# Low tail products of neighbouring first-layer tiles, side by side in the two row halves of TensorE

## The diff under test

The product of the low tail weights leaves the list of eight for all tiles but the first and the last of a block (or slot), and is done with 64 rows: low weights by high activations only; the product of low weights by low activations, which the 128-row form brought with it, is left out there. The products of the second tile of a step and of the first tile of the next step are issued one behind the other, the one in rows 0 to 63 into this step's bank, the other in rows 64 to 127 into the next step's bank, where it opens the sum. The high tail activations are copied into rows 64 to 127 of a new tile (`xT_d`, `yT_d`) by ScalarE. The waits for the next bank stand ahead of the pair, at the end of a step, where they stood at the start of the next. In a narrow slot the two fills form one pair. Declarations and one call are left out below.

```diff
--- before.py
+++ after.py
@@ -184,6 +184,7 @@
         xT_h = sb1("xT_h", [P, 2, 2, 256], F32R)
         xT_l = sb1("xT_l", [P, 2, 2, 256], F32R)
         xT_t = sb1("xT_t", [P, 2, 256], F32R)
+        xT_d = sb1("xT_d", [P, 256], F32R)
         x2s = sb1("x2s", [P, 2, DL])
         neg1 = sb1("neg1", [P, 1])
         half1 = sb1("half1", [P, 1])
@@ -275,6 +277,7 @@
         FILL0 = [sum(fills[:s]) for s in range(NS + 1)]
         HL0 = FILL0
         OUT0 = [sum(WIDTH[:s]) for s in range(NS + 1)]
+        YTAIL0 = [sum(3 if c == "P" else 1 for c in KINDS[:s]) for s in range(NS)]
         NARROW0 = [KINDS[:s].count("H") for s in range(NS + 1)]
 
         def gathers(s, half):
@@ -630,6 +633,9 @@
                 act.activation(xT_h[:, bass.ds(t % 2, 1), :, cols].rearrange("p a c t -> p (a c) t"), bank_num[:, 0:256].rearrange("p (c t) -> p c t", c=2), ACT.Copy).then_inc(sm["xh_ready"], 1)
                 act.activation(xT_t[0:TAIL, bass.ds(t % 2, 1), cols].rearrange("p a t -> p (a t)"), bank_num[0:TAIL, 256:384], ACT.Copy).then_inc(sm["xh_ready"], 1)
 
+            def x_tail(t):
+                act.activation(xT_d[64:64 + TAIL, :], xT_t[0:TAIL, bass.ds(t % 2, 1), :].rearrange("p a t -> p (a t)").bitcast(F32), ACT.Copy).then_inc(sm["xd_ready"], 1)
+
             def relu_part(t, p):
                 n = t * NP1 + p
                 act.wait_ge(sm["h_ready"], n + NP1 + 2)
@@ -679,10 +687,13 @@
                     relu_part(t, p)
                     if att and p == 7:
                         x_high(t + 1, 1)
+                        act.wait_ge(sm["xh_ready"], t * 4 + 8)
                     if p >= 1:
                         g_high(t, p - 1)
                     elif prev:
                         g_high(t - 1, NP1 - 1)
+                    if att and p == 7:
+                        x_tail(t + 1)
                     square_part(t, p)
                     if att and p in (1, 5):
                         exp_gate(t + 1, p // 4)
@@ -720,6 +731,8 @@
                 act.wait_ge(sm["y_ready"], s + 1)
                 act.activation(yT_h[:, :, 0:n], bank_s[:, :].rearrange("p (c t) -> p c t", c=2)[:, :, 0:n], ACT.Copy).then_inc(sm["yh_ready"], 1)
                 act.activation(yT_t[0:TAIL, 0:n], bank_num[0:TAIL, 0:n], ACT.Copy).then_inc(sm["yh_ready"], 1)
+                act.wait_ge(sm["yh_ready"], s * 2 + 2)
+                act.activation(yT_d[64:64 + TAIL, 0:n], yT_t[0:TAIL, 0:n].bitcast(F32), ACT.Copy).then_inc(sm["yd_ready"], 1)
 
             def h_high(s, p):
 
@@ -1225,17 +1238,32 @@
                 xl0, xl1 = (xT_l[:, turn, c, :].rearrange("p a t -> p (a t)") for c in range(2))
                 xt = xT_t[:, turn, :].rearrange("p a t -> p (a t)")
                 n = t * NP1 + p
+                xd = xT_d[64:64 + TAIL, :]
                 if p == 0:
                     pe.wait_ge(sm["xl_ready"], t * 4 + 5)
-                pe.wait_ge(sm["r_done"], n + 1)
-                pe.wait_ge(sm["u_done"], n + 1)
+                    pe.wait_ge(sm["r_done"], n + 1)
+                    pe.wait_ge(sm["u_done"], n + 1)
                 for i in range(2):
                     f = slice((2 * p + i) * P, (2 * p + i + 1) * P)
                     terms = [(wi_h[:, 0, f], xh0), (wi_h[:, 1, f], xh1), (wi_th[:, f], xt),
-                             (wi_l[:, 0, f], xh0), (wi_l[:, 1, f], xh1), (wi_tl[:, f], xt),
+                             (wi_l[:, 0, f], xh0), (wi_l[:, 1, f], xh1),
                              (wi_h[:, 0, f], xl0), (wi_h[:, 1, f], xl1)]
+                    opened, shared = i == 0 and p > 0, i == 1 and p < NP1 - 1
+                    if 2 * p + i in (0, NT1 - 1):
+                        terms.append((wi_tl[:, f], xt))
                     for a, (l, r) in enumerate(terms):
-                        mm = pe.matmul(bank_h[p % 2][:, i * 256:(i + 1) * 256], l, r, start=a == 0, stop=a == len(terms) - 1)
+                        mm = pe.matmul(bank_h[p % 2][:, i * 256:(i + 1) * 256], l, r, start=a == 0 and not opened, stop=a == len(terms) - 1 and not shared)
+                if p < NP1 - 1:
+
+                    after = slice((2 * p + 2) * P, (2 * p + 3) * P)
+                    if p == 0:
+                        pe.wait_ge(sm["xd_ready"], t + 1)
+                    else:
+                        pe.wait_ge(sm["xtail_done"], t * (NP1 - 1) + p)
+                    pe.wait_ge(sm["r_done"], n + 2)
+                    pe.wait_ge(sm["u_done"], n + 2)
+                    pe.matmul(bank_h[(p + 1) % 2][:, 0:256], wi_tl[64:64 + TAIL, after], xd, start=True, stop=False).then_inc(sm["xtail_done"], 1)
+                    mm = pe.matmul(bank_h[p % 2][:, 256:512], wi_tl[0:TAIL, f], xt[0:TAIL], start=False, stop=True)
                 mm.then_inc(sm["h_ready"], 1)
 
             def second(t, p):
@@ -1300,8 +1328,8 @@
 
             def body(t, prev, att):
                 for p in range(NP1):
-                    if not prev and p % 4 == 0:
-                        pe.wait_ge(sm["wi_lo"], p // 2 + 2)
+                    if not prev and p in (0, 3):
+                        pe.wait_ge(sm["wi_lo"], 4 if p else 2)
                     if not prev and p % 4 == 2:
                         pe.wait_ge(sm["wo_lo"], p // 4 + 1)
                     if not prev and p == 2:
@@ -1362,16 +1390,31 @@
                 i2 = s % 2
                 if p == 0:
                     pe.wait_ge(sm["yl_ready"], s * 2 + 2)
-                if p % 2 == 0:
-                    pe.wait_ge(sm["w1_lo"], s * 2 + p // 2 + 1)
-                bank_free(s, p)
+                    pe.wait_ge(sm["w1_lo"], s * 2 + 1)
+                    bank_free(s, p)
+                to, then = (bank_h[(FILL0[s] + p + d) % 2] for d in range(2))
                 for i in range(2):
                     f = slice((2 * p + i) * P, (2 * p + i + 1) * P)
                     terms = [(w1_h[i2][:, 0, f], yT_h[:, 0, :]), (w1_h[i2][:, 1, f], yT_h[:, 1, :]), (w1_h[i2][:, 2, f], yT_t[:, :]),
-                             (w1_l[i2][:, 0, f], yT_h[:, 0, :]), (w1_l[i2][:, 1, f], yT_h[:, 1, :]), (w1_l[i2][:, 2, f], yT_t[:, :]),
+                             (w1_l[i2][:, 0, f], yT_h[:, 0, :]), (w1_l[i2][:, 1, f], yT_h[:, 1, :]),
                              (w1_h[i2][:, 0, f], yT_l[:, 0, :]), (w1_h[i2][:, 1, f], yT_l[:, 1, :])]
+                    opened, shared = i == 0 and p > 0, i == 1 and p < 3
+                    if 2 * p + i in (0, NT2 - 1):
+                        terms.append((w1_l[i2][:, 2, f], yT_t[:, :]))
                     for a, (l, r) in enumerate(terms):
-                        mm = pe.matmul(bank_h[(FILL0[s] + p) % 2][:, i * 256:(i + 1) * 256], l, r, start=a == 0, stop=a == len(terms) - 1)
+                        mm = pe.matmul(to[:, i * 256:(i + 1) * 256], l, r, start=a == 0 and not opened, stop=a == len(terms) - 1 and not shared)
+                if p < 3:
+
+                    after = slice((2 * p + 2) * P, (2 * p + 3) * P)
+                    if p == 0:
+                        pe.wait_ge(sm["yd_ready"], s + 1)
+                    else:
+                        pe.wait_ge(sm["ytail_done"], YTAIL0[s] + p)
+                    if p == 1:
+                        pe.wait_ge(sm["w1_lo"], s * 2 + 2)
+                    bank_free(s, p + 1)
+                    mm = pe.matmul(to[:, 256:512], w1_l[i2][0:TAIL, 2, f], yT_t[0:TAIL, :], start=False, stop=True)
+                    pe.matmul(then[:, 0:256], w1_l[i2][64:64 + TAIL, 2, after], yT_d[64:64 + TAIL, :], start=True, stop=False).then_inc(sm["ytail_done"], 1)
                 mm.then_inc(sm["h2_ready"], 1)
 
             def first_narrow(s, half):
@@ -1379,13 +1422,21 @@
                 i2, f, c = s % 2, slice(512 * half, 512 * half + 512), slice(0, P)
                 if half == 0:
                     pe.wait_ge(sm["yl_ready"], s * 2 + 2)
-                pe.wait_ge(sm["w1_lo"], s * 2 + half + 1)
-                bank_free(s, half)
+                    pe.wait_ge(sm["w1_lo"], s * 2 + 1)
+                    bank_free(s, half)
+                to, then = (bank_h[(FILL0[s] + half + d) % 2] for d in range(2))
                 terms = [(yT_h[:, 0, c], w1_h[i2][:, 0, f]), (yT_h[:, 1, c], w1_h[i2][:, 1, f]), (yT_t[:, c], w1_h[i2][:, 2, f]),
-                         (yT_h[:, 0, c], w1_l[i2][:, 0, f]), (yT_h[:, 1, c], w1_l[i2][:, 1, f]), (yT_t[:, c], w1_l[i2][:, 2, f]),
+                         (yT_h[:, 0, c], w1_l[i2][:, 0, f]), (yT_h[:, 1, c], w1_l[i2][:, 1, f]),
                          (yT_l[:, 0, c], w1_h[i2][:, 0, f]), (yT_l[:, 1, c], w1_h[i2][:, 1, f])]
                 for a, (l, r) in enumerate(terms):
-                    mm = pe.matmul(bank_h[(FILL0[s] + half) % 2][:, :], l, r, start=a == 0, stop=a == len(terms) - 1)
+                    mm = pe.matmul(to[:, :], l, r, start=a == 0 and half == 0, stop=a == len(terms) - 1 and half == 1)
+                if half == 0:
+
+                    pe.wait_ge(sm["yd_ready"], s + 1)
+                    pe.wait_ge(sm["w1_lo"], s * 2 + 2)
```

(8 more changed lines are left out.)

## The computation

```python
h = x @ w_in                                  # 3072x320 @ 320x2048
g = np.where(h >= 1, h, np.where(h <= -1, 0.0, (h + 1) ** 2 / 4))
x2 = g @ w_out                                # 3072x2048 @ 2048x320
logits = x2 @ w_gate                          # 8 experts, argmax and softmax
...
h = np.maximum(xe @ w1[e], 0.0)               # 320 -> 1024, rows of expert e
ye = h @ w2[e]                                # 1024 -> 320
out[mask] = gate_w[mask, None] * ye
```

## Where the time went without the edit

| what | value |
|---|---|
| time, median of 3 runs | 841.44 us (839.86 to 843.38) |
| the profiled execution, own time | 841.28 us |
| its span in the trace | 839.5 us |
| TensorE matmul (PE) busy | 764.7 us, 91% |
| VectorE (DVE) busy | 590.1 us, 70% |
| ScalarE (ACT) busy | 423.9 us, 50% |
| GpSimd (POOL) busy | 313.3 us, 37% |
| share of the chain of waits by PE | 84% |
| of it first dense layer, L1238 | 22% |
| of it second dense layer, L1250 | 21% |
| of it first expert layer, wide L1374, narrow L1388 | 8%, 3% |

### Profiler output for the unedited kernel

One profiled execution on the slowest core, in us unless ns is written; L12 is line 12 of the kernel. 1 busy time (PEld: TensorE's weight loads), 2 busy tenths in 40 slices (PEclk: granted clock), 3 DMA queues, 4 the chain that ended last, 5 costly groups with the idle time before them and its releaser, 6 DMA issues.

```text
span 839.5 us, 17158 instructions
## 1 busy us (share of the span) xinstructions
PE 764.7 (91%) x5762; PEld 743.2 (89%) x5762; DVE 590.1 (70%) x986; ACT 423.9 (50%) x649; POOL 313.3 (37%) x296
## 2 busy tenths in 40 slices
PE   2888999999999999999999999616999999999994
PEld 1888999999999999999999999506998999999994
DVE  4555768788888888787878784536676777776750
ACT  3024445454554546464545455315666676676751
POOL 3342534544545344444443434332222333231111
PEclk9999999999999999999999999957999999999998
DMA  7942222333232223222222200058753344627200
GB/s 214 310 142 74 76 89 82 96 90 103 86 98 76 88 73 88 73 88 89 73 89 73 89 1 17 16 177 242 235 177 102 111 116 170 205 80 234 83 20 5
DMA packets 40274, 91.28 MB, mean 109 GB/s; under 512 B 6782, under 2 KB 24322, under 8 KB 38827
## 3 DMA queue, kind: packets, MB, share of 16 engines
q1 hardware_dynamic: 36346, 81.69, 31.4%
q0 software_dynamic: 3888, 9.08, 3.8%
HBM read 105.63 MB, written 9.33 MB: 137 GB/s over the span
## 4 chain that ended last, share of the span: by engine, by line
PE 84%; DVE 6%; DMA 3%; issue 3%; ACT 2%; SPq 0%; POOLq 0%; POOL 0%; DVEq 0%; ACTq 0%
PE bank L1238 22%; PE bank L1250 21%; PE bank L1426 13%; PE bank L1374 8%; PE bank L1193 5%; PE bank L1388 3%; PE bank L1184 3%; PE bank L1201 2%; DVE w_l L1039 2%; PE bank L1210 2%; ACT w_h L715 1%; PE bank L1266 1%; PE bank L1264 1%; PE bank L1265 1%; DMA tab<-slot_table,rowi 1%
## 5 line engine op out<-in xcount | busy, mean ns | idle before, releaser
L508 POOL TENSOR_TENSOR g_t<-u_t,r_t 128x512 f32<-128x512 f32 x96 | 135.9, 1416 | 259.0 <-ACT u_t L642 259.0
L637 ACT ACTIVATE r_t<-bank,neg 128x512 f32<-128x512 f32 x96 | 66.0, 688 | 188.1 <-PE bank L1238 188.1
L1250 PE MATMUL bank<-wo_h,g_h 128*128 128x328 f32 x384 | 127.3, 331 | 1.2 <-DVE g_l L927 1.2
L921 DVE TENSOR_SCALAR u_t<-bank 128x512 f32<-128x512 f32 x96 | 66.2, 689 | 82.2 <-ACT r_t L637 51.6
L1250 PE MATMUL bank<-wo_h,g_l 128*128 128x328 f32 x384 | 120.2, 313 | 0.0
L1250 PE MATMUL bank<-wo_l,g_h 128*128 128x328 f32 x384 | 120.1, 313 | 0.0
L574 POOL DMA_INDIRECT out_x<-ob,idx_tok x31 | 37.5, 1209 | 183.8 <-ACT ob L751 170.3
L642 ACT ACTIVATE u_t<-u_t,half 128x512 f32<-128x512 f32 x96 | 69.5, 724 | 39.5 <-DVE u_t L921 38.3
L857 DVE TENSOR_TENSOR_SCAN W<-W,cst 128x512 f32<-128x512 f32 x48 | 83.5, 1743 | 3.7 <-DMA W<-decays 3.7
L1238 PE MATMUL bank<-xT_h,wi_h 128*128 (+1 forms) x384 | 78.6, 287 | 1.6 <-issue 1.6
L1426 PE MATMUL bank<-w_h,h_h 128*128 128x320 f32 x248 | 78.1, 315 | 1.1 <-DVE h_l L1059 1.1
(11 more groups left out here) (211 smaller groups left out, 1934.5 us busy)
## 6 DMA issues: line engine op xcount, KB each, us to landing
raw<-in_w SPq DMA_DIRECT2D x12, 1280.0 KB
W<-decays SPq DMA_DIRECT2D x24, 512.0 KB, 5.1
raw<-in_w SPq DMA_DIRECT2D x12, 1024.0 KB
raw2n<-in_w SPq DMA_DIRECT2D x7, 1280.0 KB
raw1n<-in_w SPq DMA_DIRECT2D x7, 1024.0 KB
raw<-in_w SPq DMA_DIRECT2D x24, 256.0 KB
qG<-in_q SPq DMA_DIRECT2D x24, 180.0 KB
qT<-in_qt SPq DMA_DIRECT2D x48, 80.0 KB
```

The costliest lines, as they stand in the source:

```text
L508: pool.tensor_tensor(g_t[p % 2][:, :], u_t[p % 2][:, :], r_t[p % 2][:, :], ALU.add).then_inc(sm["g_done"], 1)
L637: act.activation(r_t[p % 2][:, :], bank_h[p % 2][:, :], ACT.Relu, bias=neg1[:, 0:1]).then_inc(sm["r_done"], 1)
L921: dve.tensor_scalar(u_t[p % 2][:, :], bank_h[p % 2][:, :], 1.0, -1.0, ALU.min, ALU.max).then_inc(sm["u_done"], 1)
L1250: mm = pe.matmul(bank_acc[tt][:, 0:DL], l[p % 4][:, c], r[:, f, :], start=f == 0 and a == 0, stop=f == NT1 - 1 and a == 2)
```

## On the chip

Change in run time: +1.9%.

The changed kernel takes 857.07 us (median of 4 runs, 856.83 to 860.63), the kernel before 841.06 us beside it: the ratio is 1.0186 (95% interval 1.0169 to 1.0203), 16.0 us slower. I had forecast 832 us.

What follows compares the result with a forecast made beforehand. TensorE was taken to bound the kernel where the change acts. Savings of 6 us in the dense stage, 2 us in wide and 1 us in narrow expert slots, about 9 us, gave 832 us, range 824 to 844.

Steps and rivals of the forecast that it cites:

- TensorE bounds the dense stage: Dense stage: TensorE is busy 99.99 of 100 us at full clock, so shortening its stream shortens the kernel.
- The two halves work side by side: Pairs of half-row products: the two row halves overlap, but not for nothing, judged from sixteen score products in 1.09 us.
- A pair costs 0.15 to 0.20 us: Pairs in the dense stage: with part of the pauses each saves about 0.07 us, 84 pairs 6 us.
- the way to the other side: Every pair pays both pauses, 0.34 against 0.24 us: 120 pairs add 12 us, 853 us; slower by over 0.5%: chance 0.12.
- the 0.14 us per pair of score products: Score products in the row halves: sixteen take 1.09 us, 0.068 us each or 0.14 us a pair.
- The earlier wait for the next bank: Dense stage: the earlier bank wait should cost nothing, for ScalarE waits for TensorE (158.4 us), not the other way round.
- ScalarE's copies are off the path: ScalarE's extra copies of the high tail activations: off the path, with no cost counted in the sum.
- The expert stage has slack of its own: Expert stage: TensorE already waits 7.8 us for VectorE's low parts; saving counted 2 us for wide slots, 1 us for narrow.

## Review

### Why the prediction was wrong

The main cause: each time TensorE's stream passes from 128-row to 64-row products and back it pauses, and a pair is too short to pay for that. The low tail products of two tiles, which took 0.24 us as full products, take 0.40 to 0.51 us as a pair among full products. A single low tail product of 64 rows put into the kernel before at 96 places, with no pair, no moved wait and no second bank, added 20.1 us (862.3 against 842.2 us). The changed kernel with 128 rows in the very same place took 846.8 us instead of 857.1. I had forecast 6 us less for the dense stage and 3 us less for the expert stage; they grew by 10.8 and 3.7 us.

- **TensorE bounds the dense stage, so its stream is the time: right but for one point.** Its records filled 99.99 of 100 us, and its steps grew by 0.83 us in each of ten blocks, 8.3 of the 10.8 us; most of the rest is the last block, in which no scores shelter a pair. The point is the product of scores and decays in step 2: before and after the change it starts 0.22 us behind VectorE's write of WS, whatever TensorE saved ahead of it.
- **The two halves work side by side: right.** Both records of a pair start together. With both products in the same half the kernel took 873.1 us instead of 857.1 us, and with each pair issued twice 872.5 us, 0.12 us for each further pair.
- **A pair costs 0.15 to 0.20 us, with part of the pauses: wrong, and this is the step that failed.** I had read the pauses at the scores, 0.09 us on the way in and 0.11 us on the way out, and then counted them only in part, with nothing in the trace that let them shrink. What a pair among full products cost was 0.40 to 0.51 us (0.53 us in step 2, with some 0.2 us of waiting for WS in it), so even the sum that I gave as the way to the other side (0.34 us a pair) was too low. The way out is the longer part: 0.32 us from the start of the pair to the next full product and 0.05 to 0.10 us more behind it. The scores couldn't show that: sixteen products share one passage in and one out. So the 0.14 us per pair of score products, from which I started, was a price inside a run of half-row products, not that of a pair alone.
- **Ahead of the scores the passages are there anyway**, and there the pair costs only 0.05 to 0.09 us. These are 2 of 7 pairs of a block; the other five lose 0.16 to 0.29 us each. I had counted all pairs alike.
- **The earlier wait for the next bank costs nothing in the dense stage: right.** TensorE waited 0.6 us in all for it. With the waits and the changes of bank in place and full rows, the products started without a pause.
- **ScalarE's copies are off the path: wrong, by some 2 us (estimated).** The copy of the dense stage stands ahead of ScalarE's square and delays the chain from there over GpSimd to VectorE's WS by 0.47 us (ready 11.12 us behind the start of a block instead of 10.65 us). The slower stream of the changed kernel hides about half of that; some 0.2 us are left in each of nine blocks. Where pairs stood only ahead of the scores, it showed in full: TensorE waited 0.6 us per block and in five places went on at the lower clock, 851.7 us, and 842.4 us with the copy moved behind the square, with WS back at 10.64 us.
- **The expert stage has slack of its own: right in kind.** There 36 wide pairs add 0.25 us each (0.49 against 0.24) and 7 narrow ones 0.14 us (by the same reading, 0.61 against 0.47 us), 10 us together, but the stage grew by 3.7 us: the 7.8 us that TensorE had waited for VectorE's low parts vanished from the list, as the slower fills give VectorE the time it needs (an inference; no run changed this alone). The 3.7 us are uncertain by themselves: with the expert stage of the kernel before and changes in the dense stage alone it took 272.9, 273.0 and 273.9 us, against 275.1 us in the kernel before (and these waits 5.6 to 6.2 us), so it grew by 3.7 to 5.9 us. Here is what L1405 and L1416 of the changed kernel waited for (us, times):

```profile
  DVE yT_t L1059: 16.4, 4
  issue: 0.2, 1
...
  issue: 2.7, 13
```

The Trainium skill, page TensorEngine Tiling (Array Packing), section Key Properties, says: "Changing tiling mode (not just tile) drains the TensorE". The traces here fit that and give the price: 0.28 to 0.39 us for both passages together (0.40 to 0.51 us less the step of 0.12 us). Its section Theoretical Speedup allows "Up to 2×" for a small dimension of 64 or less; a second pair behind the first had it, two products for the 0.12 us that one full product takes, but a pair alone took longer than two full products.

What stays open: whether the pauses are TensorE running empty or the weight load that no longer starts 0.12 us ahead of its product; the traces show both together, and no run took them apart. Nor is it shown what decides whether the granted clock falls after a wait for WS: it fell after waits of 0.6 and 0.78 us, in five of ten blocks in the one kernel and in one block in the other, and not after one of 0.94 us in the kernel before.

### What to carry to other kernels

Price a half-row product by where it stands. Among full-row products one or two of them cost 0.40 to 0.51 us here, each further pair 0.12 us, and next to other half-row work 0.05 to 0.09 us; so gather them in one run, or put them beside work of that shape, or leave them full. Before an averaged price is taken from a long run of a shape, look at the first and the last of the run: there lies what a short one pays. And where one engine is busy all the time, look for the points at which it starts a fixed time behind another engine's write, here 0.22 us: what is saved ahead of such a point is lost, and an extra operation on the other engine's chain is paid there.

### What the runs showed of the hardware

- Two 64-row products of fp32r in different row halves and banks, issued back to back, start within 0.01 us of each other, and a pair of 256 columns costs one step of 0.12 us in a run of such pairs.
- A passage from full to half rows delays the stream by 0.09 us before the record starts, and the first half-row record is 0.10 us longer than the next (0.38 against 0.28 us), with no moved wait and no change of bank involved (the lone product in the kernel before).
- Among products of one kind a weight load starts 0.12 us ahead of its product; at a passage, into half rows and back, it starts with it (207.04 and 207.04 us, 207.35 and 207.36 us).
- A product that waited for VectorE started 0.22 us behind the end of VectorE's record (236.43 and 236.65 us, 241.20 and 241.42 us).
- A lone half-row product ahead of full ones takes as long as a pair: 0.31 us to the next full product, against 0.32 us.
- TensorE's granted clock went from 2.4 to 1.2 GHz for 3.4 us in five places of the dense stage, in the kernel in which it waited 0.6 us for VectorE in each block; not every such wait was followed by it. With the wait down to 0.2 us at most from the second block on, only the first place was left, in a block with a wait of 0.78 us; the kernel before waited 0.94 us there and kept 2.4 GHz.
